# Two steps of a dense layer moved between the scores and the outputs of a chunked recurrence

**Profile.** One profiled execution on the slowest core, in us unless ns is written; L12 is line 12 of the kernel. 1 busy time (PEld: TensorE's weight loads), 2 busy tenths in 40 slices (PEclk: granted clock), 3 DMA queues, 4 the chain that ended last, 5 costly groups with the idle time before them and its releaser, 6 DMA issues. The chain is left out here.

```text
span 1201.6 us, 43917 instructions
## 1 busy us (share of the span) xinstructions
PE 1116.7 (93%) x19715; PEld 889.9 (74%) x19715; DVE 681.9 (57%) x1118; ACT 385.4 (32%) x598; POOL 226.5 (19%) x241
## 2 busy tenths in 40 slices
PE   3489999999999999999999999999679999999996
PEld 3478999998999999899999898888654444444443
DVE  5657657676767576666766675532254444444441
ACT  1323232333424243333333142332203333333331
POOL 6073111111111030211111110000011222222221
PEclk8658999999999999999999999998869999999998
DMA  8532323232424041322323220206590000111100
GB/s 160 131 48 47 48 57 48 54 54 45 62 40 68 8 82 24 64 42 57 51 54 54 45 41 8 56 3 258 142 345 19 26 31 32 34 34 34 34 26 5
DMA packets 107440, 74.20 MB, mean 62 GB/s; under 512 B 76526, under 2 KB 97009, under 8 KB 107250
## 3 DMA queue, kind: packets, MB, share of 16 engines
q0 software_dynamic: 11136, 32.13, 14.4%
q1 hardware_dynamic: 90370, 33.87, 11.6%
q10 hardware_dynamic: 5744, 5.35, 1.7%
HBM read 58.73 MB, written 13.24 MB: 60 GB/s over the span
## 5 line engine op out<-in xcount | busy, mean ns | idle before, releaser
L322 DVE SCALAR_TENSOR_TENSOR hraw<-hraw 128x512 f32<-128x512 f32 x96 | 66.3, 691 | 157.7 <-ACT hraw L290 157.7
L290 ACT COPY hraw<-cps 128x512 f32<-128x512 f32 x96 | 56.2, 585 | 274.6 <-PE cps L226 274.6
L1784 PE MATMUL ey_ps<-w,ehT 128*64 x448 | 126.9, 437 | 2.1 <-DVE ew2b L1870 2.1
L237 PE MATMUL cps<-wout_high,hT_high 128*128 128x320 f32 x384 | 128.5, 335 | 0.1
L1786 PE MATMUL ey_ps<-ew2b,ehT 128*64 128x320 f32 x448 | 126.9, 437 | 0.0
L237 PE MATMUL cps<-wout_high,hT_low 128*128 128x320 f32 x384 | 118.6, 309 | 0.0
L237 PE MATMUL cps<-wout_low,hT_high 128*128 128x320 f32 x384 | 118.6, 309 | 0.0
L222 PE MATMUL cps<-xT_high,win_high 128*128 128x256 f32 x384 | 111.3, 290 | 3.1 <-ACT hraw L290 1.4
L1784 PEld LDWEIGHTS ey_ps<-w,ehT 128*64 128x64 f32 x448 | 61.9, 138 | 67.9 <-issue 19.6
L222 PE MATMUL cps<-xT_high,win_low 128*128 128x256 f32 x384 | 108.6, 283 | 0.0
L222 PE MATMUL cps<-xT_low,win_high 128*128 128x256 f32 x384 | 108.4, 282 | 0.0
(11 more groups left out here) (233 smaller groups left out, 2411.5 us busy)
## 6 DMA issues: line engine op xcount, KB each, us to landing
w<-in_moe_w SPq DMA_DIRECT2D x8, 1280.0 KB, 14.2
w<-in_moe_w SPq DMA_DIRECT2D x8, 1024.0 KB, 13.3
wa<-in_w POOLq DMA_DIRECT2D x12, 320.0 KB, 7.9
wa<-in_a POOLq DMA_DIRECT2D x12, 320.0 KB, 8.1
bk<-in_b POOLq DMA_DIRECT2D x24, 160.0 KB, 4.8
bk<-in_k POOLq DMA_DIRECT2D x24, 160.0 KB, 5.1
rv<-in_r POOLq DMA_DIRECT2D x24, 160.0 KB, 4.4
rv<-in_v POOLq DMA_DIRECT2D x24, 160.0 KB, 5.1
```

The lines of the kernel that those rows point to most:

```text
L237: mm = nc.tensor.matmul(ps[:, OO + s, 0:DM], hT[y][:, i % 2, h, s * P:s * P + P], wout[x][:, 2 * i + h, :], start=(i == 0 and h == 0 and ( ...
L290: nc.scalar.copy(hraw[:, i % 2], ps[:, HH:HH + 2, 0:2 * P]).then_inc(h_raw, 1)
L322: nc.vector.scalar_tensor_tensor(out=hraw[:, i % 2], in0=h, scalar=SLOPE, in1=h, op0=ALU.mult, op1=ALU.max).then_inc(h_leaky, 1)
L1784: nc.tensor.matmul(y_ps[halves[0], s % 2, 0:DM], hT[:, half, f, 0:HT], wt["w2"][:, bass.ds(e, 1), half * 4 + f, :], start=first, stop=last)
```

**Starting point.**

- median of 3 runs: 1209.9 us (1200.62 to 1211.15)
- profiled execution: 1203.28 us, span 1201.6 us
- mean granted TensorE clock: 0.95
- TensorE (PE) busy: 1116.7 us, 93%
- VectorE (DVE) busy: 681.9 us, 57%
- ScalarE (ACT) busy: 385.4 us, 32%

**Task.**

```python
for t in range(S):                                  # _attn_ref, S = 768, D = 40
    y[:, :, t] = np.einsum('bhd,bhde->bhe', rt, state)
    Sa = np.einsum('bhde,bhe->bhd', state, at)
    state_decay = state * wt[:, :, None, :] - np.einsum('bhd,bhe->bhde', Sa, bt)
    state = state_decay + np.einsum('bhd,bhe->bhde', vt, kt)
...
h = x @ w_in                                        # _moe_ref, [3072, 320] @ [320, 2048]
g = np.maximum(0.01 * h, h)
return (g @ w_out).astype(np.float32)               # @ [2048, 320]
...
expert_idx = np.argmax(logits, axis=1)              # _moe2_ref, 8 experts, 1024 hidden
...
h = np.maximum(xe @ w1[e], 0.0)
out[mask] = gate_w[mask, None] * (h @ w2[e])
```

**Modification.** In the main part of a chunk, TensorE runs `down` 5 and `up` 7 behind the first half of the scores instead of behind the state product, `down` 6 behind the second half, and `down` 7 behind the outputs. VectorE applies `leaky` 7 behind the mask of the first half of the scores and makes `low` 7 behind the mask of the second half. ScalarE's order is not changed.

```diff
@@ TensorE, main part of chunk n (m = n - 1)
                 if more:
                     products(p, 0)
                 state(n)
-                if dense:
-                    down(pe, m, 5)
-                    up(pe, m, 7)
                 if more:
                     products(p, 1)
                 scores(n, 0)
                 if dense:
-                    down(pe, m, 6)
+                    down(pe, m, 5)
+                    up(pe, m, 7)
                 scores(n, 1)
                 if dense:
+                    down(pe, m, 6)
+                outputs(n)
+                if dense:
                     down(pe, m, 7)
-                outputs(n)
                 if more:
                     turn_state(n)
@@ VectorE, the same part
                 if dense:
                     low(dve, m, 6)
                 state(n)
-                if dense:
-                    leaky(dve, m, 7)
                 if more:
                     l_in(p, 1)
                 scores(n, 0)
                 if dense:
+                    leaky(dve, m, 7)
+                scores(n, 1)
+                if dense:
                     low(dve, m, 7)
-                scores(n, 1)
```

**Outcome.** The edit hardly moved the run time (+0.5%).

| | before | after |
|---|---|---|
| median of the timed runs beside each other | 1206.76 us (18 runs, 1198.99 to 1212.27) | 1211.75 us (18 runs, 1204.48 to 1216.03) |
| profiled execution | 1203.28 us, span 1201.6 us | 1210.33 us, span 1208.6 us |

The ratio is 1.005, with a 95% interval of 1.0031 to 1.0069: the change makes the kernel half a per cent slower, a small loss that is clear of the noise.

What follows compares the result with a forecast made beforehand. TensorE was taken to bound the chunk loop, busy 47.03 of 48.00 us; savings of 2 to 3 us against costs of 2 to 5 us would not show above the spread, giving 1210 us, range 1200 to 1217.

Steps and rivals of the forecast that it cites:

- the sum behind it, 2 to 3 us saved and 2 to 5 us lost: Whole kernel: minus 2 to 3 us plus 2 to 5 us, nothing that shows above the spread of the runs.
- Every matmul, copy and byte stays, so the time can come only from waits: Chunk loop: only order changes; few TensorE waits are left: 1.8 us gated output, 1.3 us masked scores, 2.6 us uT.
- The outputs ahead of the last step save the wait for the gated output, 1.8 us: End of a chunk: outputs start 1.9 to 2.0 us earlier, the second matrix's step hides their gating, and 1.8 us go.
- VectorE's triangular solve starts some 3 us earlier, and that is worth little: Behind the lower products: lt, its store and load, and the solve start 3 us earlier; TensorE hardly waits behind the solve.
- The first half of the scores waits 0 to 0.3 us a chunk for st: Scores, now 1.0 us after the state product instead of 4.9 us: wait for st's addition, 0 to 3 us in all.
- In the last chunk 1 us for st and 0.8 us for x2: Last chunk: no products cover st, costing 1 us; x2's copy behind the last step is exposed for about 0.8 us.
- The scores' second mask ends just before the step of large matmuls over it does: Second half of the scores: mask ends at about 287.7, the step over it at 288.1, so it is just hidden.
- the way to 1223 us, by VectorE's order: Leaky step waiting for ScalarE ahead of the second mask delays outputs 1.2 us in eleven chunks; slower by over 1%: 0.08.

**Why the prediction was right, and what it didn't see.**

The prediction was 1210 us in a range of 1200 to 1217, with "within 1%" at 0.86. Measured were 1211.75 us and a ratio of 1.005 (1.0031 to 1.0069). The forecast held; the sum behind it, 2 to 3 us saved and 2 to 5 us lost, came out too small, and most of the measured loss of 5 to 7 us comes from a term that it didn't have. That 1210 lies so near to 1211.75 us is in part luck: the forecast stood on a first median of 1209.9 us for the kernel before, which is 1206.76 us over all its runs, and a loss that it didn't foresee filled the gap.

The main cause: the change made a row of five blocks of small matmuls, 640 instructions with no large step in it, and TensorE ran out of instructions in it. Waits of the PE with nothing in the profile that ends them (here called waits without a releaser) grew from 4.8 to 10.6 us between chunk 1 and chunk 11, where the time grew by 6.4 us. Each long one ends 1.2 to 1.8 us after a packet of 256 instructions has landed, and in all eight kernels timed here each of these waits, long or short, stands 193 or 194 instructions behind a multiple of 256, counted from TensorE's first. With one step of the second matrix (12 large matmuls) put back into the row, and all else as changed, the kernel took 1201.32 us against 1202.81 us for the kernel before beside it, a ratio of 0.9983 (0.9965 to 1.0). With 172 unused instructions ahead of everything, the long stalls went from chunks 1, 4, 7 and 10 to chunks 3, 6 and 9.

Point by point:

- "Every matmul, copy and byte stays, so the time can come only from waits": right, 1118.4 us of PE busy against 1116.7 us. The step that failed is the next: the waits counted were those for other engines. The trace of before already had 5.0 us of waits with no releaser (2.0 us ahead of the state product, 2.4 us ahead of the turned state), and both stand behind two or three blocks of small matmuls in a row. The sum had no term for them, and so none for what a longer row would do.
- The outputs ahead of the last step save the wait for the gated output, 1.8 us: the direction was right, the size was not, as 1.2 us went. Of the 1.8 us only 0.75 us stood in chunks that have a last step, and all of that went; the other 1.08 us stood in chunk 0, where nothing was moved, and is 0.56 us in the kernel after. Moving this one step back ahead of the outputs made the changed kernel slower still by the medians (1.0092 of before, 1.0059 to 1.0125, against 1.0031 to 1.0069).
- VectorE's triangular solve starts some 3 us earlier, and that is worth little: right. The mask ahead of it ends 3.5 us sooner (4.36 us behind the state product's start, against 7.85 us), and the one wait for its blocks inside the loop, 0.45 us, is gone.
- The first half of the scores waits 0 to 0.3 us a chunk for st. Right: in a chunk without stalls it begins 2.51 us after the state product's start, 0.14 us after st's addition has ended (2.37 us), and its products would have let it begin 0.17 us sooner.
- In the last chunk 1 us for st and 0.8 us for x2. Both as said; these are the PE's rows there, the scores and the turn of x2:

```profile
812.75 0.27 PE L678 MATMUL cps<-rvT,uT 40*64 40x64 f32 x2 [1.02 <-DVE st L1052]
826.71 0.87 PE L247 MATMUL cps<-ident,x 128*128 128x128 f32 x6 [0.78 <-ACT x L303]
```

- The scores' second mask ends just before the step of large matmuls over it does: right. In a chunk without stalls it ends 10.12 us behind the state product's start and the outputs begin at 10.62 us; no wait for it came up in the chunks with a dense layer, so the way to 1223 us, by VectorE's order, didn't happen.

The clock isn't the cause. Between chunks 1 and 11 the granted clock stood at 0.5 (1.2 GHz) for 13.7 us in the kernel before and for 10.2 us in the kernel after, the slower one having less of it.

**What to carry to other kernels.**

Small matmuls in a row have a price that no operand shows: count the instructions between two large steps, and where many blocks of small ones stand together, leave a large step among them even if each block's data would be ready. Read the waits without a releaser before a reordering, as they tell where the supply is already short. Here one of the two large steps between the state product and the products, and the other between the halves of the scores, took the loss away. Waits for data that a move removes (2.0 us here between chunks 1 and 11) are easily outweighed by stalls of this kind (5.7 us more).

**What the runs showed of the hardware.**

- TensorE's instructions come in packets of 16,384 bytes, 158 in this kernel; the two closest started 3.1 us apart, and a packet took 0.9 to 1.7 us. A stall of 0.5 us or more ended 1.23 to 1.79 us after a packet's end, in all of 44 cases in six kernels.
- The stalls follow the position of an instruction in the program: in the eight kernels timed here all 98 waits of the PE over 0.15 us without a releaser, from 60 us on, stood 193 or 194 instructions behind a multiple of 256. 172 unused instructions at the start (160 packets) moved them by one chunk, as a chunk is 2990 instructions, 174 over a multiple of 256.
- Products of 64 x 64 in four corners of the array took 0.98 us for 64 pairs; the same work as 32 pairs of 64 x 128 took 1.83 us. Half the instructions were nearly twice the time.
